# Attention's first set of passes placed in the room of later weight chunks, and x split straight from PSUM

### What is the reference?

```python
def _attn_ref(q, k, v, f):            # q, k, v (4, 8, 576, 64), f (4, 8, 576)
    scores = scale * np.matmul(q, k.transpose(0, 1, 3, 2))
    log_f = np.log(np.clip(f, 0.0001, 1.0))
    cum = np.cumsum(log_f, axis=-1)
    decay = cum[:, :, :, None] - cum[:, :, None, :]
    causal = np.triu(np.ones((S, S), dtype=bool), k=1)
    scores = np.where(causal, -1000000000.0, scores + decay)
    scores = scores - np.max(scores, axis=-1, keepdims=True)
    attn = np.exp(scores)
    attn = attn / (np.sum(attn, axis=-1, keepdims=True) + 1e-09)
    return np.matmul(attn, v)
# x = attention output as (2304, 512)
# layer 1: h = x @ w_in (512 x 2048); g = max(h, 0) + alpha * min(h, 0); x = g @ w_out (2048 x 512)
# layer 2: h = x @ w_in2; g = h if h >= 1, 0 if h <= -1, else (h + 1)**2 / 4; out = g @ w_out2
```

### What was edited?

Only the first set and the first block of layer 1 are touched, but for the second score product of the later sets, which is over 66 contracted rows where it was over 128.

- The q, k and v of the first set are loaded in two or three groups of heads and lie, raw and split, in the places of the weight chunks 8 to 15, so each pass has a place of its own; a chunk is loaded into its place after the score or value product of the pass there.
- A score of the first set is three products over 64 (66 with the decay rows) contracted rows where it was two over 128; ScalarE makes one copy of q and k a pass where it made three. Eight small DMAs bring the decay rows of the eight passes.
- The x of the first block is split straight from PSUM: ScalarE copies the high part (`fetch`) and VectorE subtracts the low part (`join`); before, VectorE copied the result raw, and ScalarE and GpSimd split it later.
- The weight chunks 0 to 7 get their high part from a casting DMA, as 8 to 15 did.
- `WHEN[0]` has new times; the order of the passes stays.

```diff
+HOME = FC - H
+QK_GROUPS = [(0, 2), (2, 5), (5, H)]
+V_GROUPS = [(0, 3), (3, H)]
...
-        "load_qk": [-3.654], "load_cum": [-2.811], "load_v": [-1.379], "high": [-2.198], "low": [-2.53],
-        "score": [-1.667, -1.528], "reduce": [-1.426, -1.18], "exp": [-1.047, -0.868], "v_high": [0.37],
-        "v_low": [0.136], "rden": [-0.923], "norm": [-0.637], "turn": [0.02], "evacuate": [0.359], "pt_low": [0.34],
-        "value": [0.674], "join": [0.839],
+        "low": [-2.5], "score": [-1.9, -1.85], "reduce": [-1.8, -1.65], "exp": [-1.6, -1.4], "rden": [-1.1],
+        "norm": [-0.95], "turn": [-0.7], "evacuate": [-0.15], "pt_low": [0.07], "v_low": [-0.9], "value": [0.3],
+        "fetch": [0.5], "join": [0.7],
+        "high": [-2.95], "v_high": [-1.25],
...
     for c in range(FC):
         if c < W1_FIRST:
             time, lag = SET0_LAST - (H - (H * c + H // 2) / W1_FIRST + W1_BEFORE) * SET0_EVERY, W1_LAG * SET0_EVERY
         else:
             time, lag = W1_LATER + (c - W1_FIRST) * W1_LATER_EVERY, W1_LATER_LAG
-        steps += [(time + lag, ("w_low", c))]
-        steps += [(time, ("w_high", c))] if c < W1_FIRST else [(time - W1_HIGH_AHEAD, ("load_high", c))]
+        steps += [(time + lag, ("w_low", c)), (time - W1_HIGH_AHEAD, ("load_high", c))]
         steps += [(time - W1_AHEAD, ("load_w1", c))] if c > 0 else []
     return [step for _, step in sorted(steps, key=lambda a: a[0])]
...
+        def qk_home(n):
+
+            return w_hi[:, HOME + n, :]
+
+        def v_home(n):
+
+            return w_lo[:, HOME + n, 0:2 * SPLIT_X // P * D]
...
                 if c >= W_SEMS:
                     w_low_wait(sp, c - W_SEMS)
+                if c >= HOME:
+                    sp.wait_ge(s_pv, groups(c - HOME + 1))
                 sp.dma_start(w_raw[:, c, :], w1[c, :, :]).then_inc(s_w[c % W_SEMS], 16)
...
+            def load_qk_first(g):
+                n0, n1 = QK_GROUPS[g]
+                sp.dma_start(first_raw[0:D, HOME + n0:HOME + n1, 2 * SPLIT_X:4 * SPLIT_X],
+                             qk[n0:n1, 0:D, 0:2 * SPLIT_X].rearrange("h p s -> p h s")).then_inc(s_qk0[g], 16)
+
+            def load_v_first(g):
+                n0, n1 = V_GROUPS[g]
+                kt = SPLIT_X // P
+                sp.dma_start(w_raw[:, HOME + n0:HOME + n1, kt * D:2 * kt * D],
+                             v[n0:n1, :, 0:kt, :].rearrange("h p k d -> p h (k d)")).then_inc(s_v0[g], 16)
+
+            def rows_first(n):
+                sp.dma_start(qk_home(n)[D:D + 2, 3 * SPLIT_X:4 * SPLIT_X].bitcast(F32),
+                             cum_parts[n:n + 1, :, 0:SPLIT_X].bitcast(F32)).then_inc(s_cum0[group_of(QK_GROUPS, n)], 16)
+
             sp.dma_start(f_sb[:, :], f).then_inc(s_f, 16)
-            load_qk(0)
-            load_qk(1)
-            load_v(0)
-            sp.wait_ge(s_rows, 2)
+            load_qk_first(0)
+            load_v_first(0)
+            load_qk_first(1)
             sp.wait_ge(s_cum_lo, 1)
-            for n in range(2):
-                sp.dma_start(lo[D:D + 2, n, QW:QW + SPLIT_X].bitcast(F32),
-                             cum_parts[n:n + 1, :, 0:SPLIT_X].bitcast(F32)).then_inc(s_cum_in[n], 16)
+            for n in range(H):
+                rows_first(n)
             load_w1(0)
-            sp.wait_ge(s_cum_lo, 2)
-            sp.dma_start(cum_dram, cum_parts[:, :, :].bitcast(F32)).then_inc(s_cum_st, 16)
+            load_qk_first(2)
+            load_v_first(1)
             sp.dma_start(alpha_sb[:, :], alpha).then_inc(s_alpha, 16)
...
                 if at == 0:
                     pe.wait_ge(s_qklo, n + 1)
-                    pe.wait_ge(s_qhi, n + 1)
-                    pe.wait_ge(s_cum_in[n % 2], 16 * (n // 2 + 1))
+                    if n < H:
+                        g = group_of(QK_GROUPS, n)
+                        pe.wait_ge(s_cum0[g], 16 * (QK_GROUPS[g][1] - QK_GROUPS[g][0]))
+                    else:
+                        if n == H:
+                            pe.wait_ge(s_rows, 1)
+                        pe.wait_ge(s_qhi, n + 1 - H)
+                        pe.wait_ge(s_cum_in[n % 2], 16 * ((n - H) // 2 + 1))
                 ge(pe, s_ttr, free)
+                if n < H:
+                    q_at, w, t, to = BASE[i], KEYS[i], qk_home(n), ps_s[:, banks[0], 0:KEYS[i]]
+                    for at_q in (q_at, 2 * SPLIT_X + q_at):
+                        nc.tensor.matmul(to, t[0:D, at_q:at_q + P], t[0:D, SPLIT_X:SPLIT_X + w], start=at_q == q_at, stop=False)
+                    nc.tensor.matmul(to, t[0:D + 2, q_at:q_at + P], t[0:D + 2, 3 * SPLIT_X:3 * SPLIT_X + w],
+                                     start=False, stop=True).then_inc(s_score, 1)
+                    return
                 q_at, w = QW - (shape.q1 - BASE[i]), KEYS[i] // len(banks)
                 for part, bank in enumerate(banks):
                     k_at = QW + part * w
                     nc.tensor.matmul(ps_s[:, bank, 0:w], lo[:, n % 2, q_at:q_at + P], hi[:, n % 2, k_at:k_at + w],
                                      start=True, stop=False)
-                    last = nc.tensor.matmul(ps_s[:, bank, 0:w], hi[:, n % 2, q_at:q_at + P], lo[:, n % 2, k_at:k_at + w],
+                    last = nc.tensor.matmul(ps_s[:, bank, 0:w], hi[0:D + 2, n % 2, q_at:q_at + P], lo[0:D + 2, n % 2, k_at:k_at + w],
                                             start=False, stop=True)
                 last.then_inc(s_score, 1)
...
                     if n < H:
-                        for v0, part in ((0, 0), (0, 1), (D, 0)):
-                            last = nc.tensor.matmul(ps_o[0:D, n % 2, o0:o0 + w], v_st[:, n % 2, kt, v0:v0 + D],
+                        for v0, part in ((0, 0), (0, 1), (SPLIT_X // P * D, 0)):
+                            last = nc.tensor.matmul(ps_o[0:D, n % 2, o0:o0 + w], v_home(n)[:, v0 + kt * D:v0 + kt * D + D],
...
-                            pe.wait_ge(s_xlo[step[2]], 1)
+                            pe.wait_ge(s_join, 2 * X_PARTS[step[2]][1])
...
+                if kind == "high" and n < H:
+                    act.wait_ge(s_qk0[group_of(QK_GROUPS, n)], 16)
+                    nc.scalar.activation(qk_home(n)[0:D, 0:2 * SPLIT_X], first_raw[0:D, HOME + n, 2 * SPLIT_X:4 * SPLIT_X],
+                                         ACT.Copy).then_inc(s_qkhi0, 1)
...
+                if kind == "v_high" and n < H:
+                    act.wait_ge(s_v0[group_of(V_GROUPS, n)], 16)
+                    half = SPLIT_X // P * D
+                    nc.scalar.activation(v_home(n)[:, 0:half], w_raw[:, HOME + n, half:2 * half], ACT.Copy).then_inc(s_vhi0, 1)
...
+                    if n < H:
+                        rows = slice(D * (n % 2), D * (n % 2) + D)
+                        nc.scalar.activation(x_hi[rows, n % H // 2, 0:qw], ps_o[0:D, buf, 0:qw], ACT.Copy).then_inc(s_ocopy, 1)
+                        return
...
-                if what[0] == "w_high":
-                    w_high(what[1])
-                elif what[0] == "x_high":
+                if what[0] == "x_high":
...
-                        dve.wait_ge(s_pv, groups(n + 1))
-                        nc.vector.tensor_copy(x_raw[D * (h % 2):D * (h % 2) + D, h // 2, 0:qw],
-                                              ps_o[0:D, buf, 0:qw]).then_inc(s_join, 1)
+                        dve.wait_ge(s_ocopy, n + 1)
+                        rows = slice(D * (h % 2), D * (h % 2) + D)
+                        nc.vector.tensor_tensor(x_lo[rows, h // 2, 0:qw], ps_o[0:D, buf, 0:qw],
+                                                x_hi[rows, h // 2, 0:qw].bitcast(F32), ALU.subtract).then_inc(s_join, 1)
...
-            nc.vector.memset(hi[D:2 * D, :, 0:QW].bitcast(F32), 0.0).then_inc(s_clear, 1)
-            dve.wait_ge(s_clear, 1)
-            nc.vector.memset(hi[D:D + 2, :, 0:QW].bitcast(F32), -1.0 / SCALE).then_inc(s_rows, 1)
+            nc.vector.memset(w_hi[D:D + 2, HOME:FC, 0:SPLIT_X].bitcast(F32), -1.0 / SCALE).then_inc(s_const, 1)
...
+                if what[0:2] == ("rden", 2):
+                    nc.vector.memset(hi[D:D + 2, :, 0:QW].bitcast(F32), -1.0 / SCALE).then_inc(s_rows, 1)
+                    for part in range(len(X_PARTS)):
+                        nc.vector.memset(prob[:, part, PAD:], 0.0).then_inc(s_xlo[part], 1)
...
+                if kind == "low" and n < H:
+                    pool.wait_ge(s_qkhi0, n + 1)
+                    t = qk_home(n)
+                    nc.gpsimd.tensor_tensor(t[0:D, 2 * SPLIT_X:4 * SPLIT_X], first_raw[0:D, HOME + n, 2 * SPLIT_X:4 * SPLIT_X],
+                                            t[0:D, 0:2 * SPLIT_X].bitcast(F32), ALU.subtract).then_inc(s_qklo, 1)
...
             def load_high(c):
+                if c >= W_SEMS:
+                    w_low_wait(pool, c - W_SEMS)
+                if c >= HOME:
+                    pool.wait_ge(s_score, tiles(c - HOME + 1))
                 nc.gpsimd.dma_start(w_hi[:, c, :], w1[c, :, :]).then_inc(s_w_cast[c % W_SEMS], 16)
```

(48 more changed lines are left out.)

58 lines of the change are left out of this document (31 added, 27 removed).

### What does the profiler show before the change?

How to read it: one execution, slowest core, us unless ns; L and a number is a source line. 1 busy time by engine, 2 the same in 40 slices (tenths; PEclk the granted TensorE clock), 3 DMA queues, 4 the chain that set the end, 5 groups by cost and what they waited for, 6 DMA issues and landing times.

```text
span 1034.7 us, 17527 instructions
## 1 busy us (share of the span) xinstructions
PE 998.4 (96%) x6249; PEld 916.2 (89%) x6249; DVE 573.7 (55%) x1461; ACT 477.7 (46%) x1103; POOL 555.7 (54%) x548
## 2 busy tenths in 40 slices
PE   4679999999999999999999999999999999999998
PEld 3568999999999999999999998888888888888898
DVE  7588755655665666566556456552433525243345
ACT  7646766655665665666654242431312214132222
POOL 5767866667776877776776445632314213231322
PEclk9989999999999999999999999999999999999999
DMA  5682242142332322332421245011001101100010
GB/s 193 221 286 71 66 125 69 48 124 73 86 91 76 95 82 67 91 93 68 121 72 36 73 163 186 0 37 46 1 1 41 41 0 41 41 0 0 20 42 21
DMA packets 42683, 77.74 MB, mean 75 GB/s; under 512 B 4528, under 2 KB 25072, under 8 KB 42608
## 3 DMA queue, kind: packets, MB, share of 16 engines
q1 hardware_dynamic: 41456, 72.57, 22.7%
q0 software_dynamic: 1152, 4.19, 1.3%
HBM read 62.97 MB, written 13.78 MB: 74 GB/s over the span
## 4 chain that ended last, share of the span: by engine, by line
PE 92%; DVE 4%; issue 2%; ACT 1%; DMA 1%; SPq 0%; POOL 0%; DVEq 0%; ACTq 0%
PE ps_u L655 29%; PE ps_u L669 28%; PE ps_s L669 10%; PE ps_s L655 10%; PE ps_t L610 4%; PE ps_s L595 3%; PE ps_o L635 3%; PE ps_s L597 2%; PE ps_o L631 2%; DVE w_lo L932 1%; PE ps_o L624 1%; DVE rden L859 1%; DVE pt L865 1%; PE ps_u L685 0%; ACT prob L739 0%
## 5 line engine op out<-in xcount | busy, mean ns | idle before, releaser
L1023 POOL TENSOR_TENSOR g_lo<-g_tmp,g_hi 128x288 fp32r<-128x288 f32 (+3 forms) x208 | 198.1, 959 | 350.0 <-ACT g_hi L773 349.8
L669 PE MATMUL ps_u<-g_hi,w_hi 128*128 128x288 f32 (+3 forms) x672 | 213.7, 318 | 0.5 <-DVE y_sum L915 0.5
L655 PE MATMUL ps_u<-x_hi,w_hi 128*128 128x288 f32 (+3 forms) x664 | 213.3, 321 | 0.1
L669 PE MATMUL ps_u<-g_lo,w_hi 128*128 128x288 f32 (+3 forms) x672 | 210.9, 314 | 0.0
L669 PE MATMUL ps_u<-g_hi,w_lo 128*128 128x288 f32 (+3 forms) x672 | 210.2, 313 | 0.0
L655 PE MATMUL ps_u<-x_lo,w_hi 128*128 128x288 f32 (+3 forms) x664 | 210.1, 316 | 0.0
L655 PE MATMUL ps_u<-x_hi,w_lo 128*128 128x288 f32 (+3 forms) x664 | 209.5, 316 | 0.0
L778 ACT ACTIVATE g_tmp<-g_tmp,half_col 128x512 f32<-128x512 f32 (+1 forms) x80 | 54.6, 682 | 283.9 <-DVE g_tmp L899 283.9
L1006 POOL TENSOR_TENSOR prob<-prob,rden 128x576 f32<-128x576 f32 (+4 forms) x160 | 125.8, 812 | 72.5 <-DVE rden L861 72.5
L669 PEld LDWEIGHTS ps_u<-g_hi,w_hi 128*128 128x128 f32 x672 | 126.6, 188 | 7.6 <-DVE y_sum L915 0.7
L655 PEld LDWEIGHTS ps_u<-x_hi,w_hi 128*128 128x128 f32 x664 | 126.8, 191 | 7.1 <-DVE g_tmp L890 0.3
(11 more groups left out here) (86 smaller groups left out, 1791.0 us busy)
## 6 DMA issues: line engine op xcount, KB each, us to landing
qk_raw<-qk SPq DMA_DIRECT2D x48, 384.0 KB, 3.3
w_raw<-w SPq DMA_DIRECT2D x32, 512.0 KB, 5.8
v_raw<-v SPq DMA_DIRECT2D x32, 160.0 KB, 2.5
w_hi<-w POOLq DMA_DIRECT2D x8, 512.0 KB, 5.8
y<-y_sum SPq DMA_DIRECT2D x4, 1024.0 KB, 4.5
qk_raw<-qk SPq DMA_DIRECT2D x8, 448.0 KB, 4.4
y_scratch<-y_sum SPq DMA_DIRECT2D x6, 576.0 KB, 3.9
x_raw<-y_scratch SPq DMA_DIRECT2D x4, 768.0 KB, 4.4
```

The lines of the kernel that those rows point to most:

```text
L655: last = nc.tensor.matmul(unit_bank(T, u), w[:, fc, P * k:P * k + P], x[:, k, 0:n], start=(k == 0 and x is xh and w is w_hi), stop=(k == K ...
L669: last = nc.tensor.matmul(unit_bank(T, u), w[:, fc, DM + P * m:DM + P * m + P], x[:, c, 0:n], start=(c == 0 and w is w_hi and x is gh), st ...
L1023: nc.gpsimd.tensor_tensor(gl[:, fc % HALF, 0:w], gt[:, fc % RING, 0:w], gh[:, fc % HALF, 0:w].bitcast(F32), ALU.subtract).then_inc(s_glo, 1)
```

### How fast was the old version?

| | |
|---|---|
| time, median of 3 | 1032.31 us (1032.08 to 1036.43) |
| profiled execution, own time | 1036.59 us |
| its span | 1034.7 us |
| PE, DVE, ACT, POOL busy over the span | 96%, 55%, 46%, 54% |
| 20 to 30 us: PE, DVE, ACT, POOL busy, DMA share | 7.84, 8.15, 9.02, 6.46 us of 10, 0.66 |
| 40 to 50 us | 5.73, 3.99, 5.11, 7.43 us of 10, 0.87 |
| 50 to 60 us (granted clock 0.79) | 6.97, 5.79, 3.25, 4.07 us of 10, 0.90 |
| 70 to 80 us (granted clock 0.83) | 7.49, 9.77, 4.05, 5.22 us of 10, 0.67 |
| 90 to 100 us | 9.30, 8.99, 7.24, 7.68 us of 10, 0.28 |
| 100 to 120 us | 20.00, 14.39, 16.08, 16.16 us of 20, 0.24 |

### Faster or slower?

The edit cost 0.89% of the run time.

| | before | with the change |
|---|---|---|
| time, median (lowest to highest), 5 runs each | 1033.87 us (1032.08 to 1036.43) | 1042.34 us (1039.28 to 1044.97) |
| ratio | | 1.0089, 95% interval 1.0069 to 1.0108 |
| profiled execution, own time and span | 1036.59 and 1034.7 us | 1039.28 and 1037.5 us |

A forecast was written before the change was run, and what follows sets the result against it. The loop through ScalarE's PSUM copy was to space the first-set passes, with PE full from about 90 us; +6 (loop) + 2 (start) - 2 (last pass) - 0.5 (x split, chunks) gave +5.5: 1038 us, between 1028 and 1044.

The forecast's parts named there:

- The frame: First set ends near 54 us; PE is full from about 90 us, so early losses reach the end unless partly absorbed.
- the loop: First set: value product, ScalarE copy, second exponential, reciprocal, chunk split, smaller half; about 5.0 us a pass, +6 in all.
- the start: Start of kernel: eight row transfers, 0.7 us issue each, delay the first chunk to near 15 us; about +2 us.
- The last pass has no chunk split ahead of its smaller half: Last pass of the first set: no chunk split before its smaller half, so -2 us.
- With no more x split on ScalarE and GpSimd and chunks loaded ahead: No more x split on ScalarE and GpSimd, chunks loaded ahead: perhaps 0.5 us comes back.
- The two added score products a pass lie in PE's idle time: First-set passes: the two added score products fit in PE's idle time; no term in the sum.
- The added 4 MB of casting loads find room: The other casting loads move 4 MB while the queues are under 75% busy; no term in the sum.
- The later part of the kernel stays as it is: From about 90 us on PE is full; no gain or loss of its own was forecast there.
- The strongest case for the other side: Loop stays near 3.6 us, first set ends some 3 us early, 1027 us; faster by over 0.5% had chance 0.17.

### Why was the prediction right in sum, and wrong in its parts?

The forecast was 1038 us, slower by 5.5 us, with a range of 1028 to 1044; measured were 1042.3 us and +8.5. The frame held: the first set was forecast to end near 54 us instead of 48, and ended at 53.63 instead of 48.06, and most of that delay goes through to the end, where PE is full from 100 us on.

The main cause of the loss is that the first set ends 5.6 us later, and most of that arises in its first two passes. Their first score product waits for the decay rows, which landed at 11.18 us beside large loads, and starts 3.1 us later (11.32 us, before 8.19); the second pass takes 5.87 us where it took 3.93. So VectorE's second smaller half (the low part of the transposed probabilities) starts at 26.51 us where it was 22.23, +4.3 us; the next five passes take 4.42 us each where they took 4.00, +2.1 us; and 0.8 us comes back at the end of the set, where the value product no longer waits for a load of v. Later blocks of layer 1 add 3.3 us, and layer 2 gives back 1.7. That the delay arises there is read from the two traces; no single piece that was undone in the changed kernel brought more than 0.8 us of it back, and two together 1.36 us, so how the 5.6 us divide among causes is shown for the loop and open for the start.

- *A loop through ScalarE's copy of the result from PSUM makes each pass 1.0 us longer, +6 us.* The loop is there, but it was mis-sized: 0.42 us a pass and +2.1 us in five passes. The forecast added terms to 4.95 us; in the chain of a later pass they are 0.41 us from ScalarE's copy to the exponential (forecast 0.52), 0.63 (0.7), 0.28 for the reciprocal (0.5), 1.23 for the chunk split, 0.61 for the smaller half (0.69) and 1.23 for the value product (1.31), together 4.39. With the copy behind the second exponential, and the subtraction of x later, the passes were 4.15 us apart, with x taken raw as before 4.12 us; so the copy's place costs about 0.3 of the 0.42 us. Right under it lies a floor that was not forecast: GpSimd's row of normalisation, v split, issue of a casting load and q and k split (1.89 + 0.42 + 0.55 + 1.29, 4.15 us) fills a pass as well. The normalisation took 0.97 us in every first-set pass before and takes 1.89 us in seven of eight now, where VectorE's chunk split has started 0.16 to 0.18 us ahead of it; in the one pass where a memset comes between, it still takes 0.97 us (at 24.13 us). PE, too, has about 4.2 us a pass (scores 2.3, value product 1.2, transposes 0.7).
- *The start loses 2 us, as eight row transfers stand ahead of the first weight chunk.* Wrong in the cause, and too small: 2.3 us at the first smaller half, 4.3 at the second. Chunk 0 landed at about 14.8 us, as forecast, but its split at 15.04 us followed at once on VectorE's reciprocal and waited for no load, and chunk 1 (landed at about 19.3 us, split at 19.50) did not wait either. What held the start was the first score product: the decay rows of the first two passes landed at 11.18 us, 4.33 us after their issue, beside three casting loads of 512 KB; with the casting loads issued later, or left out for chunks 0 to 7, the first score product started at 8.6 us and not at 11.3. But in both of those kernels weight chunk 1, issued at 13.4 to 13.7 us and landing 6.4 to 6.8 us later, took over, and the first set ended no sooner (56.7 and 54.3 us; in the first of them late casting loads also stretched the later passes to 4.82 us, in the second ScalarE's copy of the chunk was back). With the chunks issued ahead of the later rows, the first score product came 0.37 us sooner, and the set ended 0.37 us sooner. Each delay hides the other; a kernel without both was not tried, so what the start is worth by itself stays open. Of the second pass's 5.9 us, 0.9 us are memsets that the change moved into it from the head of the kernel.
- *The last pass has no chunk split ahead of its smaller half, -2 us.* Wrong: that pass had none in the kernel before either (3.10 us before, 3.11 after). The term should have been 0, and made good for a part of an overrated loop.
- *With no more x split on ScalarE and GpSimd and chunks loaded ahead, 0.5 us comes back.* Not seen: from the end of the first set to PE's first full group of products it is 44.3 us before and 44.1 to 44.8 us in six kernels built on the change at the same mean clock.
- *The two added score products a pass lie in PE's idle time.* Right: with a third of the first set's score products left out, the kernel took 1039.5 and 1039.7 us where the change takes 1039.3 at a like clock. PE has 4.2 us of work a pass, just under the distance of the passes, and taking a part of it away did not bring the passes closer (4.39 us).
- *The added 4 MB of casting loads find room, since the DMA share is under 0.75.* Wrong. The casting loads alone, in the kernel before, cost 4.0 us (1036.49 us against 1032.47) and ended its first set at 53.74 us. The mean share of 0.72 and 0.66 from 10 to 30 us did not show it: a pass of the kernel before waits for its own small loads, and the one of v, of 64 KB, landed 3.1 us after its issue in the median where it was 1.9. In the changed kernel the share was 1.00 and 1.06 in these stretches; but it loads q, k and v early in a few groups, and with ScalarE's copies back in place of the eight casting loads its time was the same (1042.05 us, at a like clock 1039.5 to 1040.2).
- *The later part of the kernel stays as it is.* That was taken for granted, and was off by 1.6 us net. From the first to the last store of layer 1 the change takes 481.88 us against 478.62, although PE is full in both. There PE's 128x288 products start further apart: runs of them, taken every 24 us from 224 to 632 us, have means of 133.0 to 133.7 ns, where they were 131.1 to 132.6 (single runs overlap: 133.8 ns at 299.7 us in the kernel before). All kernels built on the change show the longer blocks of layer 1, the kernel before with only the casting loads added shows the old ones (478.69 us). Two things were changed for that stretch: the second score product reads 66 rows, not 128, and a small new tile, `warm`, placed ahead of x, moves the tiles behind it in SBUF. Neither was tried alone, so the 3.3 us stay open. Neither explains layer 2 either: it has no score products, and one kernel built on the change, with the chunks issued earlier and ScalarE's copy and VectorE's subtraction of x later, has the same tiles and yet the old time there (398.05 us, where the kernel before has 398.25 and the change 396.56). What decides layer 2's 1.7 us is open as well.

The strongest case for the other side was a first set that ends 3 us early because the copy and the exponential overlap with the products. That did not happen: the loop did not stay at 3.6 us but took 4.42, and even with x taken raw by VectorE, without ScalarE's copy, the passes were 4.12 us apart; its terms were only 0.56 us shorter in all than forecast. That the sum was right all the same is luck: the first set was forecast +6 us late and came +5.6, out of terms of which none of the three had its size.

GpSimd's normalisation doubled from 0.97 to 1.89 us where it runs beside VectorE's chunk split, an operation with both inputs in SBUF. The Trainium skill's page "SBUF — State Buffer", section "Who interferes with whom", says that a VectorE instruction with two SBUF inputs contends with a GpSimd instruction that reads SBUF, that such contention is "an exclusive lock", and that the order of issue decides which of the two blocks. The trace agrees in this case, where the later one loses the time: 0.97 us alone, 1.89 us when it starts 0.16 us behind a split of 1.22 us (15.20 and 15.04 us; the split ends at 16.26 and the normalisation at 17.09 us).

### What carries over to other kernels?

A step that copies from PSUM on an engine with an in-order queue puts everything behind it on the far side of a matrix product: look at what stands behind it in that queue (here an exponential, and with the old order the next pass's q and k), not only at its 0.4 us. At the start of a kernel, look at when the small transfers that the first product needs land, and not only at the large ones: here the first was 3.1 us late for 2 KB. When one of two such delays is removed and nothing moves, look for the second one at the same instant. Before calling transfers free by a mean DMA share, look at how long the small loads that a pass waits for take to land. A sum that is right says little of its terms: check each of them against the trace, as the errors here (+6 that was +2.1, +2 that was +4.3, -2 that was 0, and -0.8 for the load of v that was not forecast) cancelled.

### What did the hardware show that was not expected?

- A small VectorE operation can stretch by a multiple while GpSimd is at work: `rden` on 128x2 elements took 0.17 us in most passes and 1.85 us from 17.54 to 19.39 us, where GpSimd issued a casting load (from 17.46 us) and split q and k (18.07 to 19.34 us). That GpSimd is the cause was not tried. A chunk split took 1.22 us in most passes, and up to 4.49 us with the change and 5.34 us before.
- A transfer of 2 KB took 4.33 us from issue to landing beside loads of 512 KB.
- With eight casting loads of 512 KB added to the kernel before, its loads of 64 KB of v landed after 3.1 us in the median, not 1.9.
- Long rows of fp32r products keep slightly different distances in different kernels at the full granted clock: 128x288 products were 131.1 to 132.6 ns apart in the kernel before and 133.0 to 133.7 in the changed one, and 128x512 products of layer 2 233.3 and 232.4 ns (a block 89.75 and 89.38 us). One kernel built on the change had the longer distance in layer 1 together with the 233.3 ns in layer 2.
